# A retention, routing and gated MLP chain: host-transposed q and k, rows filed by expert, a likeliest-first branch

## The chip, the core and the metric

The kernel runs on one core of one Trainium2 chip. The metric is device time in microseconds (us). The kernel before takes 646.27 us, the median of three runs (646.06 to 646.58). One further execution was recorded by the hardware profiler; all rows below come from it.

## The reference

Three stages follow each other. Sizes: 2 batches, 8 heads, 768 positions, head width 64, so 1536 tokens of 512 numbers; 8 experts of inner width 1024; a last MLP of inner width 2048; all float32.

```python
# 1. retention, per batch and head
state = gamma * state + k[t] (outer) v[t];   y[t] = scale * q[t] @ state
# 2. one expert per token, no more than capacity (384) rows in each
e = argmax(x @ w_gate);  gate = softmax(x @ w_gate)[e]
out = gate * relu(x @ w1[e]) @ w2[e]
# 3. MLP over all tokens
h = x @ w_in;  result = (h * sigmoid(h)) @ w_out
```

## The kernel before

**Attention stage.** The tokens are worked off in 12 tiles of 128 (`TILES`). For each tile SyncE's queue loads q, k and v as 128 tokens by 512 numbers, four tiles ahead (`LOADS`). TensorE transposes q and k against the identity (`transpose_qk`, L811), ScalarE copies the transposes out of PSUM (`copy_qkT`, L469 and L470), TensorE forms the scores of the 8 heads (`scores`, L820: contraction over 64 rows, the even heads on array rows 0 to 63, the odd ones on 64 to 127), VectorE masks them (`mask_scores`, L611), and TensorE adds the old state's part (`carry`, L832), updates the state (L838) and adds the part within the tile (`within`, L849). VectorE scales the result to `x_sb` (L620). One tile later x is transposed (L860), the gate logits are formed (L870), VectorE picks the expert (`choose_expert`) and, one tile later again, the place in the expert (`place_rows`, L641 to L651, whose last instruction signals `routed`; the next logits wait for it). Each engine works through a list that is written out in order.

**Filing and gathering.** ScalarE multiplies the tile by its gate weight (`weigh_rows`, L491), SyncE stores it in the DRAM table `token_rows`, and GpSimd scatters the token numbers into the DRAM list `expert_ids` by expert and place (`file_tokens`, L375). A pass over an expert loads 256 numbers of that list (`load_picks`, L300) and lets GpSimd gather the rows by them (`gather_rows`, L404).

**Expert stage.** A pass takes up to 256 rows of one expert; here there are 8 passes. Each float32 operand is split into a high part (ScalarE cast, L498) and a low part (the difference: VectorE L659 for the first weights, GpSimd L383 for the second, L761 for the hidden values). A pass has 8 steps of an `up` and a `down` product (L920, L921). TensorE holds one copy of the pass loop for each of eight widths, and one `If` after the other asks whether its width is the wanted one (L969 to L973). The one that runs here has width 216. At the end of a pass GpSimd adds up the low part of the result (L430), then it gathers the rows of the pass after next, and then it makes the next low weights.

**Last stage.** Three blocks of 512 tokens go through the last MLP (L913 to L915); GpSimd scatters the token order before it (L435) and the result rows in it.

Of the kernel before, what the change touches and what calls it, by code (L numbers as in the profile page):

```python
# [39 lines left out]
NARROW = (176, 192, 200, 208, 216, 224, 240)  # L40
# [7 lines left out]
LOADS = 4  # L48
HBUF = 4
# [15 lines left out]
NO_TOKEN = 65536  # L65
# [23 lines left out]
def build(nc, q, k, v, w_gate, w1, w2, capacity, w_in, w_out, consts, out):  # L89
    ctx = ExitStack()  # L90
    with ctx:
# [7 lines left out]
        token_rows = nc.dram_tensor("token_rows", (TOKENS, DM), F32, kind="Internal").ap()  # L99
        expert_ids = nc.dram_tensor("expert_ids", (EXPERTS * TOKENS, 1), U32, kind="Internal").ap()  # L100
# [62 lines left out]
        no_ids = sb("no_ids", [PART, EXPERTS * TOKENS // PART], U32)  # L163
        pick = sb("pick", [PART, WIDE // PART], U32)
# [6 lines left out]
        with ExitStack() as early:  # L171
            q_in = sb("q_in", [PART, LOADS, DM], on=early)
            k_in = sb("k_in", [PART, LOADS, DM], on=early)
            v_in = sb("v_in", [PART, LOADS, DM], on=early)
            v_dec = sb("v_dec", [PART, 2, DM], on=early)
            qT = sb("qT", [PART, 2, DM], on=early)
            kT = sb("kT", [PART, 2, DM], on=early)
# [3 lines left out]
            x_wt = sb("x_wt", [PART, 2, DM], on=early)  # L181
            xgT = sb("xgT", [PART, DM], on=early)
# [4 lines left out]
        with ExitStack() as early:  # L187
            qk_ps = early.enter_context(nc.psum_tensor("qk_ps", [PART, 2, DM], F32))
# [19 lines left out]
        rows_cleared = sem("rows_cleared")  # L208
        no_ids_set = sem("no_ids_set")
        no_ids_out = sem("no_ids_out")  # L210
        rows_out = [sem("rows_out0"), sem("rows_out1")]
        picks_in = sem("picks_in")
        picks_turn = sem("picks_turn")
        gather_turn = sem("gather_turn")
        qk_in = [sem(f"qk_in{i}") for i in range(LOADS)]
        values_in = [sem(f"values_in{i}") for i in range(LOADS)]
        qkT_ps_done = sem("qkT_ps_done")
        qkT_done = sem("qkT_done")
# [16 lines left out]
        filed = sem("filed")  # L235
        chain = sem("chain")
        table_done = sem("table_done")
# [32 lines left out]
        q_v, k_v, v_v = ([a[i // CHUNKS].rearrange("h (c p) d -> c p h d", p=PART)[i % CHUNKS] for i in range(TILES)]  # L270
                         for a in (q, k, v))
# [6 lines left out]
        def _(sp):  # L278
            def load_qkv(t):
                if t >= LOADS:  # L280
                    sp.wait_ge(y_done, t - LOADS + 1)
                for dst, src, done in ((q_in, q_v, qk_in), (k_in, k_v, qk_in), (v_in, v_v, values_in)):
                    sp.dma_start(dst[:, t % LOADS, :].rearrange("p (h d) -> p h d", h=HEADS), src[t]
                                 ).then_inc(done[t % LOADS], 16)
# [10 lines left out]
            def store_rows(t):  # L295
                sp.wait_ge(x_wt_done, t + 1)
                sp.dma_start(token_rows[PART * t:PART * (t + 1), :], x_wt[:, t % 2, :]).then_inc(rows_out[t % 2], 16)

            def load_picks(row):
                sp.dma_start(pick[:], expert_ids[bass.ds(row, WIDE), :].rearrange("(a p) o -> p (a o)", p=PART),  # L300
                             allow_slow_non_contiguous=True).then_inc(picks_in, 16)
# [10 lines left out]
            for t in range(TILES - 6, TILES):  # L312
                store_rows(t)

            sp.wait_ge(filed, 16 * TILES)
            load_picks(0)
# [3 lines left out]
            with sp.Fori(0, n_more) as p0:  # L320
# [4 lines left out]
                sp.sem_inc(picks_turn, 1)  # L325
                load_picks(row)
# [6 lines left out]
            sp.sem_inc(picks_turn, 1)  # L333
            load_picks(row)
# [18 lines left out]
        def _(pool):  # L353
            nc.gpsimd.memset(no_ids[:], NO_TOKEN).then_inc(no_ids_set, 1)
            nc.gpsimd.memset(rows[:], 0.0).then_inc(rows_cleared, 1)
            nc.gpsimd.memset(state[:], 0.0).then_inc(setup_done, 1)

            def decay_values(t):
                if t == 0:
                    pool.wait_ge(consts_in, 16)  # L360
                pool.wait_ge(values_in[t % LOADS], 16 * (t // LOADS + 1))
                if t >= 2:
# [3 lines left out]
                                        v_in[:, t % LOADS, :].rearrange("p (h d) -> p h d", h=HEADS),  # L366
# [3 lines left out]
            def file_tokens(t):  # L370
# [16 lines left out]
            for t in range(TILES):  # L387
                decay_values(t)
                if t == 0:
                    pool.wait_ge(no_ids_set, 1)  # L390
                    pool.dma_start(expert_ids.rearrange("(p n) o -> p (n o)", p=PART), no_ids[:]
                                   ).then_inc(no_ids_out, 16)
                if t >= 3:
                    file_tokens(t - 3)
                if t >= TILES - LO_AHEAD:
                    split_dn_lo(t - TILES + LO_AHEAD, t - TILES + LO_AHEAD + 1)
            for t in range(TILES - 3, TILES):
                file_tokens(t)
            last_row = pool.to_reg(TOKENS - 1)

            def gather_rows():

                for a in range(WIDE // PART):
                    pool.indirect_dma_start(rows[:, a, :], None, token_rows,  # L404
                                            bass.IndirectOffsetOnAxis(ap=pick[:, a:a + 1], axis=0),
                                            bounds_check=last_row, oob_is_err=False
                                            ).then_inc(rows_in[a], 16)

            pool.wait_ge(rows_cleared, 1)
            for s in rows_out:  # L410
                pool.wait_ge(s, 16 * TILES // 2)
            pool.wait_ge(picks_in, 16)
            gather_rows()
# [3 lines left out]
            with pool.Fori(0, n_pass) as p:  # L417
                pool.wait_ge(picks_in, 16 * p + 32)
                pool.wait_ge(rowsT_done, p + 1)
                pool.sem_inc(gather_turn, 1)  # L420
                gather_rows()
# [40 lines left out]
        def _(act):  # L462
# [4 lines left out]
            def copy_qkT(t):  # L467
                act.wait_ge(qkT_ps_done, t + 1)
                nc.scalar.copy(qT[:, t % 2, :], qk_ps[:, 0, :])  # L469
                nc.scalar.copy(kT[:, t % 2, :], qk_ps[:, 1, :]).then_inc(qkT_done, 1)  # L470

# [15 lines left out]
            def weigh_rows(t):  # L487
                act.wait_ge(routed, t + 1)
                if t >= 2:
                    act.wait_ge(rows_out[t % 2], 16 * (t // 2))  # L490
                nc.scalar.activation(x_wt[:, t % 2, :], x_sb[:, t % 2, :], ACT.Copy,  # L491
# [9 lines left out]
            copy_qkT(0)  # L501
            for t in range(TILES):
# [4 lines left out]
                if t + 1 < TILES:  # L507
                    copy_qkT(t + 1)
# [294 lines left out]
        def _(pe):  # L803
# [78 lines left out]
            for t in range(TILES):  # L882
# [5 lines left out]
                if t + 1 < TILES:  # L888
                    transpose_qk(t + 1)
# [143 lines left out]
```

## Time and profile before

| | |
|---|---|
| median of 3 runs | 646.27 us |
| span of the profiled execution | 648.5 us |
| TensorE busy, mean granted clock | 554.6 us (86%), 0.921 |
| VectorE, ScalarE, GpSimd busy | 380.0, 290.5, 240.3 us |
| moved by DMA | 78.79 MB in 90508 packets, 44151 of them under 512 B |

The profiled execution is 2.2 us longer than the median. Busy shares are means over stages with different limits, so a change is read in its own stage: which wait ends last there. The granted clock is TensorE's, as a share of its full 2.4 GHz; 0.5 is the lower level of 1.2 GHz.

### The profile page before, as it was taken

What the parts mean: (1) busy time and instruction counts of PE and PEld (TensorE: products, weight loads), DVE (VectorE), ACT (ScalarE), POOL (GpSimd) and SP (SyncE); (2) the same over time, 40 slices, a digit from 0 to 9 for tenths busy, and PEclk for the clock granted to TensorE, in tenths of its full rate; (3) what the DMA queues carried; (4) which work ended last, traced back from release to release, by engine and by line L of the source; (5) the groups of instructions that cost most, each with busy time, mean ns of one, the idle gap of its engine ahead of it and who ended that gap; (6) DMA issues with size and microseconds to landing.
All of it is one profiled execution on the core that took longest, in us unless ns stands there. A gap on an engine that the chain in (4) does not pass through costs nothing.

```text
span 648.5 us, 9659 instructions
## 1 busy us (share of the span) xinstructions
PE 554.6 (86%) x3056; PEld 491.4 (76%) x3056; DVE 380.0 (59%) x654; ACT 290.5 (45%) x633; POOL 240.3 (37%) x207
## 2 busy tenths in 40 slices
PE   5999994069797977979778699999799999799994
PEld 4999994059697976969767588888588888688883
DVE  1345456167978889898897155553545543644421
ACT  2344553036574846757467243334433334333321
POOL 2122331143736546365463744222422223322202
PEclk9989896579897989889898699999799999899998
DMA  9668921145446363553635025232331313410001
GB/s 195 144 169 214 207 87 49 27 157 196 139 144 209 99 224 121 194 191 120 219 131 196 2 66 195 84 111 69 126 129 65 129 65 113 146 65 0 0 0 65
DMA packets 90508, 78.79 MB, mean 121 GB/s; under 512 B 44151, under 2 KB 72823, under 8 KB 90480
## 3 DMA queue, kind: packets, MB, share of 16 engines
q1 hardware_dynamic: 86416, 71.32, 36.2%
q0 software_dynamic: 3248, 6.79, 3.4%
q8 instruction: 20, 0.33, 0.2%
q10 hardware_dynamic: 816, 0.29, 0.2%
q14 instruction: 8, 0.07, 0.0%
HBM read 73.18 MB, written 6.35 MB: 123 GB/s over the span
## 4 chain that ended last, share of the span: by engine, by line
PE 74%; issue 12%; DVE 8%; DMA 2%; ACT 2%; POOL 1%; DVEq 0%; POOLq 0%; ACTq 0%; SPq 0%
PE acc_ps L920 7%; PE up_ps L913 7%; PE up_ps L914 7%; PE up_ps L915 7%; PE acc_ps L913 7%; PE acc_ps L914 7%; PE acc_ps L915 7%; PE up_ps L920 5%; DVE w_lo L659 4%; PE sc_ps L820 3%; PE y_ps L849 3%; PE acc_ps L921 3%; PE up_ps L921 2%; PE qk_ps L811 2%; DVE h_two L761 2%
## 5 line engine op out<-in xcount | busy, mean ns | idle before, releaser
L383 POOL TENSOR_TENSOR w_lo<-stage_dn,w_hi 128x512 fp32r<-128x512 f32 x112 | 146.0, 1319 | 199.0 <-ACT w_hi L498 195.7
L659 DVE TENSOR_TENSOR w_lo<-stage_up,w_hi 128x512 fp32r<-128x512 f32 x112 | 135.0, 1206 | 0.0
L920 PE MATMUL acc_ps<-h_two,w_hi 128*128 128x432 f32 x256 | 89.8, 400 | 34.0 <-DVE h_two L761 34.0
L784 DVE TENSOR_TENSOR act_out<-up_ps,act_out 128x512 f32<-128x512 f32 x48 | 33.2, 691 | 125.6 <-ACT act_out L571 125.6
L571 ACT ACTIVATE act_out<-up_ps 128x512 f32<-128x512 f32 x48 | 28.7, 598 | 155.8 <-PE up_ps L915 155.8
L920 PE MATMUL up_ps<-x_two,w_hi 128*128 128x432 f32 x256 | 92.1, 405 | 1.9 <-DVE x_two L733 1.4
L913 PE MATMUL up_ps<-mid_hi,w_lo 128*128 x192 | 77.9, 406 | 15.5 <-issue 8.0
L920 PEld LDWEIGHTS acc_ps<-h_two,w_hi 128*128 128x128 f32 x256 | 51.7, 202 | 40.2 <-POOL w_lo L383 19.8
L914 PE MATMUL up_ps<-mid_lo,w_hi 128*128 x192 | 77.6, 404 | 0.0
L915 PE MATMUL up_ps<-mid_hi,w_hi 128*128 x192 | 77.5, 404 | 0.0
L913 PE MATMUL acc_ps<-w_hi,h_two 128*128 128x512 f32 x192 | 75.0, 390 | 0.0
L914 PE MATMUL acc_ps<-w_lo,h_two 128*128 128x512 f32 x192 | 74.9, 390 | 0.0
L915 PE MATMUL acc_ps<-w_hi,h_two 128*128 128x512 f32 x192 | 74.7, 389 | 0.0
L921 PE MATMUL up_ps<-x_two,w_lo 128*128 128x216 f32 x256 | 71.2, 278 | 0.0
L921 PE MATMUL acc_ps<-h_two,w_lo 128*128 128x216 f32 x256 | 69.6, 272 | 0.0
L498 ACT CAST w_hi<-stage_dn 128x512 fp32r<-128x512 f32 x112 | 69.4, 620 | 0.0
L498 ACT CAST w_hi<-stage_up 128x512 fp32r<-128x512 f32 x112 | 69.2, 618 | 0.0
L792 DVE TENSOR_TENSOR h_two<-act_out,h_two 128x512 fp32r<-128x512 f32 x48 | 61.4, 1278 | 12.2 <-ACT h_two L583 11.9
L761 DVE SCALAR_TENSOR_TENSOR h_two<-act_out,h_two 128x256 fp32r<-128x256 f32 x64 | 54.0, 843 | 11.1 <-ACT h_two L536 10.2
L920 PEld LDWEIGHTS up_ps<-x_two,w_hi 128*128 128x128 f32 x256 | 53.1, 207 | 6.6 <-issue 2.1
L913 PEld LDWEIGHTS up_ps<-mid_hi,w_lo 128*128 128x128 f32 x192 | 37.7, 196 | 23.1 <-issue 15.1
L921 PEld LDWEIGHTS up_ps<-x_two,w_lo 128*128 128x128 f32 x256 | 54.1, 211 | 0.0
(122 smaller groups left out, 845.4 us busy)
## 6 DMA issues: line engine op xcount, KB each, us to landing
stage_up<-w SPq DMA_DIRECT2D x32, 512.0 KB, 3.7
stage_dn<-w SPq DMA_DIRECT2D x32, 512.0 KB, 4.5
stage_up<-w_in SPq DMA_DIRECT2D x24, 512.0 KB, 3.5
stage_dn<-w_out SPq DMA_DIRECT2D x24, 512.0 KB, 4.5
q_in<-q SPq DMA_DIRECT2D x12, 256.0 KB, 5.2
k_in<-k SPq DMA_DIRECT2D x12, 256.0 KB, 5.5
v_in<-v SPq DMA_DIRECT2D x12, 256.0 KB, 5.4
token_rows<-x_wt SPq DMA_DIRECT2D x12, 256.0 KB, 5.2
```

What stands on the lines that cost most here:

```text
L383: nc.gpsimd.tensor_tensor(ring_half(w_lo, ring, half), src, ring_half(w_hi, ring, half).bitcast(F32), ALU.subtract).then_inc(dn_lo_done, 1)
L498: last = nc.scalar.copy(ring_half(w_hi, ring, half), src)
L571: nc.scalar.activation(act_out[:, f % 2, :], up_ps[:, f % 2, :], ACT.Sigmoid).then_inc(sig_done, 1)
L659: nc.vector.tensor_tensor(ring_half(w_lo, ring, half), src, ring_half(w_hi, ring, half).bitcast(F32), ALU.subtract).then_inc(lo_done, 1)
L761: nc.vector.scalar_tensor_tensor(h_two[:, f % HBUF, 1, 0:WIDE], h_sum[:, f % 2, :], 0.0, h_two[:, f % HBUF, 0, 0:WIDE].bitcast(F32), ALU.m ...
L784: nc.vector.tensor_tensor(act_out[:, f % 2, :], up_ps[:, f % 2, :], act_out[:, f % 2, :], ALU.mult).then_inc(silu_done, 1)
L792: nc.vector.tensor_tensor(h_two[:, f % HBUF, 1, :], act_out[:, f % 2, :], h_two[:, f % HBUF, 0, :].bitcast(F32), ALU.subtract).then_inc(h_ ...
L913: mm(dst, lo, mhi, start=first, stop=False)
L914: mm(dst, hi, mlo, start=False, stop=False)
L915: return mm(dst, hi, mhi, start=False, stop=final)
L920: mm(halves[:, :, 0:width], hi, two[:, :, 0:width], start=first, stop=False, skip_group_check=True)
L921: return mm(halves[:, 1, 0:width], lo, two[:, 0, 0:width], start=False, stop=final, skip_group_check=True)
```

## The change

- The host lays q and k out transposed (`qkT`, 128 lanes by 1024 numbers a tile) and k and v by tokens (`kv`, 128 by 1024). TensorE's transposes of q and k and ScalarE's copies of them go; k is now loaded twice.
- The score matmuls take even and odd heads in turn, where before all even ones came first. Both signals to VectorE now come with the last two matmuls.
- `token_rows`, `expert_ids` and the gathers go. GpSimd scatters the weighted rows themselves into `expert_rows` in DRAM, 1536 row places per expert, through three buffers (`FILED`). A pass reads 256 rows in a line with two plain loads on SyncE's queue. So that unfilled places hold zeros, the first 256 of each expert are blanked: 8 transfers of 512 KB, after the loads of the first four tiles.
- The widths become (192, 200, 208, 216, 224, 232, 240) and 256, and TensorE's row of `If`s an If/Else chain that asks for 216 first. The pass count and the width class are ready before the rest of the pass table, with a signal of their own (`passes_done`).

In the tiles of the attention stage, TensorE's list reads so in a middle tile of before (sc_ps scores, rt_ps ranks and logits, xg_ps and qk_ps transposes, y_ps output, st_ps state):

```order
L820 MATMUL sc_ps<-qT,kT 128x128 x8
L876 MATMUL rt_ps<-onehot,before_b 128x8
L877 MATMUL rt_ps<-onehot,ones_b 128x8
L860 MATMUL xg_ps<-ct,x_sb 128x128 x4
L811 MATMUL qk_ps<-ct,q_in 128x128 x4
L811 MATMUL qk_ps<-ct,k_in 128x128 x4
L832 MATMUL y_ps<-state,qT 128x128 x4
L838 MATMUL st_ps<-v_dec,k_in 128x128 x4
L870 MATMUL rt_ps<-gate_w,xgT 128x8 x4
L849 MATMUL y_ps<-v_dec,probs 128x64 x8
```

and so in the changed kernel, the same place of the same engine:

```order
L761 MATMUL sc_ps<-qkT_in 128x128 x8
L819 MATMUL rt_ps<-onehot,before_b 128x8
L820 MATMUL rt_ps<-onehot,ones_b 128x8
L803 MATMUL xg_ps<-ct,x_sb 128x128 x4
L775 MATMUL y_ps<-state,qkT_in 128x128 x4
L781 MATMUL st_ps<-v_dec,kv_in 128x128 x4
L813 MATMUL rt_ps<-gate_w,xgT 128x8 x4
L792 MATMUL y_ps<-v_dec,probs 128x64 x8
```

Eight transposes are gone; all else keeps its place. At the head of the pass loop, GpSimd's list reads so in before (with what each row waits for):

```order
L417 ISA
L419 REGISTER_ALU [waits picks_in]
L404 DMA rows<-token_rows,pick 128x512 [waits rowsT_done]
L404 DMA rows<-token_rows,pick 128x512
L381 ISA
L383 TENSOR_TENSOR w_lo<-stage_dn,w_hi 128x512 [waits hi_done]
L381 REGISTER_ALU
```

and so in the changed kernel:

```order
L377 TENSOR_LOAD passes [waits table_done]
L377 ISA x2
L379 UNCONDITIONAL_BRANCH
L379 ISA
L364 TENSOR_TENSOR w_lo<-stage_dn,w_hi 128x512 [waits hi_done]
L362 REGISTER_ALU
```

The two gathers and their two waits are gone from GpSimd's loop, and the first low weights are its first work. The core of the diff:

```diff
-NARROW = (176, 192, 200, 208, 216, 224, 240)
+NARROW = (192, 200, 208, 216, 224, 232, 240)
+LIKELY = (3, 4, 2, 5, 6, 1, 7, 0)
+FILED = 3
...
-                for dst, src, done in ((q_in, q_v, qk_in), (k_in, k_v, qk_in), (v_in, v_v, values_in)):
-                    sp.dma_start(dst[:, t % LOADS, :].rearrange("p (h d) -> p h d", h=HEADS), src[t]
-                                 ).then_inc(done[t % LOADS], 16)
+                sp.dma_start(qkT_in[:, t % LOADS, :], qkT[t]).then_inc(qk_in[t % LOADS], 16)
+                sp.dma_start(kv_in[:, t % LOADS, :], kv[t]).then_inc(kv_in_done[t % LOADS], 16)
...
+            def load_rows(row):
+                for a in range(WIDE // PART):
+                    sp.dma_start(rows[:, a, :], expert_rows[bass.ds(row + PART * a, PART), :]
+                                 ).then_inc(rows_in[a], 16)
...
-                if t >= 6:
-                    store_rows(t - 6)
+                if t == LOADS - 1:
+                    sp.wait_ge(zeros_set, 1)
+                    for e in range(EXPERTS):
+                        sp.dma_start(expert_rows[TOKENS * e:TOKENS * e + WIDE, :].rearrange("(p r) d -> p r d", p=PART),
+                                     zeros[:].unsqueeze(1).to_broadcast([PART, WIDE // PART, DM])
+                                     ).then_inc(rows_blank, 16)
...
-            sp.wait_ge(filed, 16 * TILES)
-            load_picks(0)
+            for done in rows_out:
+                sp.wait_ge(done, 16 * TILES // FILED)
+            load_rows(0)
...
-                load_picks(row)
+                load_rows(row)
...
+            def file_rows(t):
                 if t == 0:
-                    pool.wait_ge(no_ids_out, 16)
-                pool.wait_ge(routed, t + 1)
-                pool.indirect_dma_start(expert_ids, bass.IndirectOffsetOnAxis(ap=row_at[:, t:t + 1], axis=0),
-                                        token_u[:, t:t + 1], None).then_inc(filed, 16)
+                    pool.wait_ge(rows_blank, 16 * EXPERTS)
+                pool.wait_ge(x_wt_done, t + 1)
+                pool.indirect_dma_start(expert_rows, bass.IndirectOffsetOnAxis(ap=row_at[:, t:t + 1], axis=0),
+                                        x_wt[:, t % FILED, :], None).then_inc(rows_out[t % FILED], 16)
...
             with pool.Fori(0, n_pass) as p:
-                pool.wait_ge(picks_in, 16 * p + 32)
-                pool.wait_ge(rowsT_done, p + 1)
-                pool.sem_inc(gather_turn, 1)
-                gather_rows()
...
             def scores(t):
-                pe.wait_ge(qkT_done, t + 1)
-                for odd in range(2):
-                    r = slice(HD * odd, HD * (odd + 1))
-                    for c in range(DC):
-                        cs = slice(PART * c, PART * (c + 1))
-                        last = mm(sc_ps[:, odd, c, :], kT[r, t % 2, cs], qT[r, t % 2, cs], start=True, stop=True)
-                    last.then_inc(scores_done, 1)
+                pe.wait_ge(qk_in[t % LOADS], 16 * (t // LOADS + 1))
+                for c in range(DC):
+                    for odd in range(2):
+                        r = slice(HD * odd, HD * (odd + 1))
+                        last = mm(sc_ps[:, odd, c, :], qkT_in[r, t % LOADS, DM + PART * c:DM + PART * (c + 1)],
+                                  qkT_in[r, t % LOADS, PART * c:PART * (c + 1)], start=True, stop=True)
+                        if c == DC - 1:
+                            last.then_inc(scores_done, 1)
...
-            pe.wait_ge(table_done, 1)
+            pe.wait_ge(passes_done, 1)
...
-            for n, width in enumerate(NARROW + (WIDE,)):
-                with pe.If(w_class == n):
-                    transpose_rows(0)
-                    with pe.Fori(0, n_pass) as p:
-                        run_pass(p, width)
+            def run_width(left):
+                if len(left) == 1:
+                    run_passes(widths[left[0]])
+                    return
+                with pe.If(w_class == left[0]):
+                    run_passes(widths[left[0]])
+                with pe.Else():
+                    run_width(left[1:])
+
+            run_width(LIKELY)
```

## Rows read from the trace of the kernel before

**Rows 1.** Busy time by stage: stretch, length, engines with instruction counts, granted clock, DMA.

```profile
18.86:100.66 81.80, 81.80 (x730) 79.59 (x730) 42.83 (x186) 36.20 (x84) 23.87 (x23) 0.96 0.65 159
133.68:354.10 220.42, 185.96 (x1088) 175.08 (x1088) 190.61 (x241) 136.50 (x332) 116.81 (x94) 0.91 0.52 172
374.00:648.50 274.50, 257.90 (x1116) 212.12 (x1114) 127.92 (x142) 101.31 (x184) 76.20 (x61) 0.97 0.24 84
```

**Rows 2.** Chain of waits, fifth tile: start us, length us, what.

```profile
43.07 1.64 PE sc_ps L820 x16
...
45.34 0.87 PE qk_ps L811 x8
46.21 0.89 PE y_ps L832 x8
...
48.00 0.79 PE rt_ps L870 x8
48.79 1.83 PE y_ps L849 x16
```

**Rows 3.** TensorE's L820 alone, one tile, in stretches: length, busy, (x) instructions.

```profile
50.55:51.10 0.55, 0.54 (x4) 1.00 1.03 387
51.10:51.55 0.45, 0.45 (x10) 1.00 0.80 285
```

**Rows 4.** Timeline of VectorE in that tile: the end of place_rows.

```profile
53.81 0.21 DVE L651 SCALAR_TENSOR_TENSOR weight<-pos,cap_f,inv 128x1 f32<-128x1 f32 x1
```

**Rows 5.** Chain of waits, first tile.

```profile
1.26 5.43 DMA k_in<-k
...
9.92 3.09 PE sc_ps L820 x16
...
14.91 1.71 PE st_ps L838 x8
16.62 2.24 PE y_ps L849 x16
```

**Rows 6.** Busy time in a stretch of full queues; the last number is GB/s.

```profile
32.00:34.00 2.00, 2.00 (x18) 1.93 (x19) 1.06 (x8) 1.09 (x4) 0.00 (x0) 1.00 1.01 358
```

**Rows 7.** Timeline from the last tile's routing to the first rows.

```profile
110.02 0.21 DVE L651 SCALAR_TENSOR_TENSOR weight<-pos,cap_f,inv 128x1 f32<-128x1 f32 x1
...
110.27 0.72 ACT L491 ACTIVATE x_wt<-x_sb,weight 128x512 f32<-128x512 f32 x1 [1.60 <-DVE weight L651]
...
130.32 1.96 PE L907 MATMUL tp_ps<-ct,rows 128*128 128x128 f32 x8 [21.20 <-issue]
```

**Rows 8.** DMA issues of two stretches: count, size, us from issue to landing.

```profile
token_rows<-x_wt SPq DMA_DIRECT2D x3, 256.0 KB, 2.9
...
out<-out_sb,block_ids POOLq DMA_INDIRECT x8, 2.7
```

**Rows 9.** Timeline of GpSimd, VectorE and TensorE at the head of a pass.

```profile
246.20 2.54 POOL L430 TENSOR_TENSOR mid_lo<-out_sb 128x512 f32 x2 [5.08 <-DVE out_sb L774]
...
251.52 6.21 POOL L383 TENSOR_TENSOR w_lo<-stage_dn,w_hi 128x512 fp32r<-128x512 f32 x5
...
247.58 1.72 DVE L659 TENSOR_TENSOR w_lo<-stage_up,w_hi 128x512 fp32r<-128x512 f32 x1
251.20 7.08 DVE L659 TENSOR_TENSOR w_lo<-stage_up,w_hi 128x512 fp32r<-128x512 f32 x1
...
258.76 0.43 PE L920 MATMUL acc_ps<-h_two,w_hi 128*128 128x432 f32 x1 [3.74 <-DVE h_two L761]
```

**Rows 10.** The same pass, TensorE alone, after its wait: granted clock behind the count.

```profile
259.76:263.05 3.29, 3.29 (x14) 0.52 1.00 330
```

**Rows 11.** Timeline of VectorE and GpSimd in the last stage: seven low weights in line.

```profile
386.09 1.84 DVE L659 TENSOR_TENSOR w_lo<-stage_up,w_hi 128x512 fp32r<-128x512 f32 x1
387.34 1.74 POOL L383 TENSOR_TENSOR w_lo<-stage_dn,w_hi 128x512 fp32r<-128x512 f32 x1
```

**Rows 12.** Timeline: VectorE in the first pass; TensorE and GpSimd after the last.

```profile
138.10 4.57 DVE L761 SCALAR_TENSOR_TENSOR h_two<-act_out,h_two 128x256 fp32r<-128x256 f32 x1 [0.33 <-ACT h_two L536]
360.66 0.79 PE L913 MATMUL up_ps<-mid_hi,w_lo 128*128 x1 [6.56 <-issue]
383.58 2.54 POOL L383 TENSOR_TENSOR w_lo<-stage_dn,w_hi 128x512 fp32r<-128x512 f32 x2 [2.98 <-DMA ids<-sorted_ids]
```

More of the change, by code:

```diff
@@ L64 @@
 C_COLS = C_WIDTH + len(NARROW)
-NO_TOKEN = 65536
 def constants():
@@ L86, in constants, with build @@
     return np.concatenate(parts, axis=1).astype(np.float32)
-def build(nc, q, k, v, w_gate, w1, w2, capacity, w_in, w_out, consts, out):
+def build(nc, qkT, kv, w_gate, w1, w2, capacity, w_in, w_out, consts, out):
     ctx = ExitStack()
@@ L397, in _ @@
             for t in range(TILES - 3, TILES):
[L398 to L412, printed above, removed]
-            gather_rows()
+                file_rows(t)
             pool.wait_ge(table_done, 1)
@@ L680, in _ @@
             n_e = seen[:, TILES % 2, :]
-            link(nc.vector.tensor_copy(pre[:, 0, ZP:], n_e))
-            nc.vector.tensor_tensor(over[:], n_e.unsqueeze(2).to_broadcast([PART, EXPERTS, NTHR]),
-                                    ct[:, C_THR:C_THR + NTHR].unsqueeze(1).to_broadcast([PART, EXPERTS, NTHR]),
-                                    ALU.is_gt)
+            nc.vector.tensor_copy(pre[:, 0, ZP:], n_e)
+            link(nc.vector.tensor_tensor(over[:], n_e.unsqueeze(2).to_broadcast([PART, EXPERTS, NTHR]),
+                                         ct[:, C_THR:C_THR + NTHR].unsqueeze(1).to_broadcast([PART, EXPERTS, NTHR]),
+                                         ALU.is_gt))
+            nc.vector.reduce_max(most[:], n_e, AX.X)
+            link(nc.vector.reduce_sum(prs[:, 0, ZP:], over[:], AX.X))
+            nc.vector.tensor_tensor(above[:], most[:].to_broadcast([PART, len(NARROW)]),
+                                    ct[:, C_WIDTH:C_WIDTH + len(NARROW)], ALU.is_gt)
+            for i, s in enumerate((1, 2, 4)):
+                if i == 1:
+                    with nc.allow_low_precision("small whole numbers"):
+                        nc.vector.reduce_sum(passes[:, 2:3], above[:], AX.X)
+                link(nc.vector.tensor_tensor(prs[:, i + 1, ZP:], prs[:, i, ZP:], prs[:, i, ZP - s:ZP + EXPERTS - s],
+                                             ALU.add))
+            nc.vector.tensor_copy(passes[:, 0:1], prs[:, 3, ZP + EXPERTS - 1:])
+            nc.vector.tensor_scalar(passes[:, 1:2], prs[:, 3, ZP + EXPERTS - 1:], -1.0, None, ALU.add
+                                    ).then_inc(passes_done, 1)
             for i, s in enumerate((1, 2, 4)):
@@ L723, in _ @@
             nc.vector.scalar_tensor_tensor(table[:, :, 1], pass_e[:], float(TOKENS), r0[:], ALU.mult, ALU.add)
-            with nc.allow_low_precision("small whole numbers"):
-                nc.vector.reduce_sum(passes[:, 2:3], above[:], AX.X)
             nc.vector.tensor_tensor(table[:, :, 2], vals[:, 1, :], r0[:], ALU.add).then_inc(table_done, 1)
@@ L831, in carry @@
                         cs = slice(PART * c, PART * (c + 1))
-                        mm(y_ps[:, cs], qT[:, t % 2, cs], state[:, c, :], start=(c == 0), stop=False,
+                        mm(y_ps[:, cs], qkT_in[:, t % LOADS, cs], state[:, c, :], start=(c == 0), stop=False,
                            skip_group_check=True)
@@ L1020, with lanes, tokens @@
     nc = bacc.Bacc("TRN2", target_bir_lowering=False, num_devices=1)
+    def lanes(a):
+        a = np.asarray(a).reshape(BATCH, DC, 2, CHUNKS, PART, HD)
+        return a.transpose(0, 3, 2, 5, 1, 4).reshape(TILES, PART, DM)
+    def tokens(a):
+        a = np.asarray(a).reshape(BATCH, HEADS, CHUNKS, PART, HD)
+        return a.transpose(0, 2, 3, 1, 4).reshape(TILES, PART, DM)
     arrays = {
-        "q": q, "k": k, "v": v, "w_gate": moe_w_gate, "w1": moe_w1, "w2": moe_w2,
+        "qkT": np.concatenate([lanes(q), lanes(k)], axis=2),
+        "kv": np.concatenate([tokens(k), tokens(v)], axis=2),
+        "w_gate": moe_w_gate, "w1": moe_w1, "w2": moe_w2,
         "capacity": np.asarray(moe_capacity).reshape(1, 1).view(np.int32),
```

102 lines of the change are left out of this document (24 added, 78 removed).

## Prediction

> **What bounds the kernel now.** I read the busy time by stage first, then the chain of waits inside a tile, then the single engines where that chain says "issue" or names VectorE. Four places come out.
>
> In the attention stage TensorE is busy for all of 81.80 us while no other engine reaches 43 us [rows 1]: here a matmul removed is time won, until another wait takes its place. Between the last tile's routing, which ends at 110.02 + 0.21 = 110.23, and the first matmul on rows at 130.32 TensorE does nothing for 20.1 us [rows 7]. In the expert stage no engine is full: TensorE 186 of 220 us, VectorE 191 [rows 1]. One pass shows why: GpSimd adds up the last result until 248.74, gathers rows until about 251.5, and then makes five low weights in one run of 6.21 us; a VectorE instruction that takes 0.68 us elsewhere begins at 251.20 and takes 7.08, so it ends only after that run, and TensorE waits 3.74 us for it [rows 9]. After the wait 14 matmuls go at 0.52 of the clock [rows 10]. The last stage is TensorE's again (257.90 of 274.50 us, rows 1), and the change leaves it alone behind its start.
>
> **The change part by part.** The sum is taken off the profiled span of 648.5 us and, since that is 2.2 us above the median of the runs, off the median of 646.27 as well.
>
> *Tiles.* A middle tile lasts from 43.07 to 50.63 (48.79 + 1.83), 7.56 us: scores 1.64, two small ranks, the x transpose, q and k transposes 0.87, old state 0.89, new state 0.89, logits 0.79, within 1.83 [rows 2]. The 0.87 goes. The scores are 16 records in 1.64 us. Their first 0.55 us hold 4, and the next 0.45 us, where the even heads' last and the odd heads' first matmuls meet, touch 10 [rows 3]: the two halves of the array already work side by side there. With even and odd heads in turn they would do so all along: 8 pairs at about 0.11 us and a first one that takes 0.1 longer, 0.98 us, so 0.66 less. That would leave 6.03 us. But the logits wait for VectorE's place_rows, which ends at 53.81 + 0.21 = 54.02 in a tile that began at 50.63, 3.39 us into it [rows 4]; the masks begin about 0.1 later, since both signals now come at the end. So the logits start 3.55 us in, and a tile takes 3.55 + 0.79 + 1.83 = 6.15: 1.4 less. Eight of the eleven tiles after the first are such; two lack the old or the new state and last 6.66 now, so win 0.5; the last wins 0.6. Together 12.8. Bounds: if mixed heads run one after another, VectorE's chain is 0.65 later, a middle tile takes 6.87, and the sum is 5.3; with no wait for the routing it is 14. ScalarE loses two copies a tile, hidden under TensorE: nothing.
>
> *First tile.* Before, k lands at 6.69, and transposes and copies delay the first scores to 9.92; within ends at 18.86 [rows 5]. After, scores need only the 512 KB of qkT. A transfer of 256 KB on an idle queue lands in 2.9 us [rows 8], the 0.26 MB of constants beside it and the other 256 KB cost 1.5 us at 358 GB/s [rows 6], so from 0.78 I get 5.2. Scores take half of 3.09 and 0.2, to 7.0; kv has landed by about 6.7, the decayed v by 7.7; new state 1.71 and within 2.24 [rows 5], with a clock that may rise later: 12.2. Gain 6.7, bounds 5 and 7.3.
>
> *Bytes.* The stage's transfers grow from some 17 to 24.4 MB: tiles 12.6 (k twice), blanks 4.2, weights 4.2, rows 3.1, constants 0.3. All sixteen engines full have moved 358 GB/s [rows 6]. In front of the fifth tile's load stand the four first loads and all blanks, 9.7 MB with its own: 27.1 us after about 2.3, so it lands at 29.4, and the fifth tile begins at 12.2 + 3 x 6.15 = 30.6. It is hidden with 1.2 us to spare; I cost it at nothing, and where that cover is gone it is a rival. GpSimd's scatter of the first tile waits for the blanks, and the fifth tile's decay of v is queued behind it on GpSimd; TensorE needs that 2.5 us into the fifth tile.
>
> *From routing to rows.* Before: 20.1 us for token numbers, list, gather, and then TensorE's four failed branches. After: routing at 110.23 on the old clock, the weighted rows at 110.99 [rows 7], GpSimd's scatter from 111.2, landed after 2.7 (the same 128 rows of 2 KB at the kernel's end, rows 8) to twice that, I take 3.4: 114.6. Then two loads of 256 KB on SyncE's queue, 2.9 and half a microsecond for the second [rows 8]: 118.1. TensorE can begin with the first half at 117.7. Its own way is shorter: the pass count is ready some 2 us after the routing, and the branch for 216 is the first, so nothing is jumped over. Against 130.32: 12.5, bounds 8 and 13.
>
> *First pass.* VectorE's hidden value waits from 138.10 to 142.67 through a gather and three low weights [rows 12]. Without the gather GpSimd is ahead and makes one low weight of 1.25 us there, so the value comes at about 139.4: 3.2. The half clock that follows costs 1.5 more, and with no long idle I let it go: 4.7.
>
> *Seven further passes.* The 2.6 us of gathers leave GpSimd's list, so its run of low weights starts at 248.8. What counts is how VectorE stands against it. In the last stage, with seven low weights in line and no gather, a VectorE instruction waits for one of GpSimd's and then goes, and GpSimd's next takes 1.74 instead of 1.27 [rows 11]: they alternate. Only behind a gather does VectorE wait for a whole run, in rows 9, in six more passes like it, and in rows 12. So I retime the pass with alternation. Low weight of step 3 at 249.30 as before [rows 9]; the first hidden value waits for GpSimd's low weight to 250.5 and ends at 250.9, where it now ends at 249.63; the second at 254.35, where TensorE would want it at 253.6; from the third on TensorE finds all ready. TensorE has been idle from 249.10 to 249.87 and from 254.87 to 258.76 in this pass, 4.66 us; after, 249.10 to 251.1 and 0.95 more, 2.95. That is 1.7. The half clock of 3.29 us costs another 1.6 [rows 10]; it came after an idle time of 3.89, and I let it go for two of 2.0 and 0.95. 3.3 a pass, 23.1 in seven. Bounds: 0.35 a pass (2.4) if VectorE stays shut out, 6.2 (44) if all idle went. The plain loads on SyncE's queue stand in front of the weights for the pass after next, which have ten microseconds to spare.
>
> The Trainium skill (SBUF — State Buffer, section "Who interferes with whom") says that GpSimd and a VectorE instruction with two SBUF inputs share a port pair under an exclusive lock, and that the second to issue blocks until the first finishes. By that rule a wait is one instruction, with or without a gather, and the passes would win nothing from alternation: the sum would be 23.1 lower. The trace agrees in rows 11 and not in rows 9, and the measurement decides.
>
> *After the last pass.* TensorE ends at 354.10 and begins the last stage at 360.66 [rows 12], past three failed branches, 2.2 us each. One jump past the other copies stays: 4.4 won. GpSimd's low weights of that stage begin at 383.58, bound to its own chain of scatters, and the first is wanted 5.2 us after it is ready, so more than 5.2 can't be won; the lower bound is 0.
>
> The sum: 12.8 + 6.7 + 12.5 + 4.7 + 23.1 + 4.4 = 64.2, so 584.3 in a profiled execution and 582 as a median.
>
> **The rivals.** *VectorE stays shut out.* If a full GpSimd list and not the gather is what shuts VectorE out, it waits from 247.58 through the result's sums and three low weights, to 252.5; TensorE stands still for 4.4 us in one piece, and the half clock stays. For it: the two always come together before the last stage. Against it: rows 11. 0.35 a pass: 603.
>
> *The clock falls all the same* after 2.0 us of idle time; no row shows an idle time between 0.8 and 3.7 at full clock. 1.6 a pass less: 593.
>
> *Scores one after another*, 7.5 less: 590. Against it: rows 3.
>
> *The queues are late.* The blanks and the second k fill the transfer engines in the attention stage. At the 218 GB/s that the 256-byte packets of the first loads reached, 24.4 MB take 112 us, the stage ends some 33 us later than I forecast, and the time is 615; a smaller shortfall gives 585 to 600. On the other side, slower than now, it ends where the stage loses all 64 us: at under 171 GB/s, 24.4 MB in 143 us. For it: loads, scatters and blanks share the sixteen engines, and GpSimd's scatters have to wait for the blanks. Against it: 358 GB/s with packets of 1 and 2 KB.
>
> **How the numbers follow.** Forecast 0.50; shut out 0.13; clock 0.16; scores 0.08; queues 0.13, of which 0.03 under 171 GB/s. The range of the forecast alone is 572 to 592. For 8 in 10 I go up to 608, which takes in the first three rivals and the milder half of the fourth, and down to 568, half of the way from the forecast to passes without the idle time. Faster or slower by 0.2% (1.3 us) is about what a measurement of this kernel can tell from no change. Slower needs the last rival's far end, 0.03; within 0.2% is 0.01; faster 0.96.
>
> **What would show it.** Scores of a tile in about 1.0 us, tiles of 6.1 to 6.2, fifth tile without a wait for its load; first matmul on rows about 7.5 us after the last routing; in the passes no VectorE instruction over about 1.8 us, TensorE idle for about 2 us and then 1 us near each pass's head, granted clock near 1, passes about 23.9 us apart where they are 27.2 now; last stage some 2 us after the last pass. I am wrong if low weights of 5 us and more remain on VectorE without any gather, or if the tiles wait for transfers.

## The result, and the profile after

The changed kernel takes 590.46 us, the median of 4 runs (588.20 to 591.79), where the kernel before takes 646.42: a ratio of 0.911 (0.908 to 0.914). Forecast were 582 us and a range of 568 to 608. In this document an execution more than 1.5% above the fastest of its kernel counts in a median and a spread, but not in a ratio. The profiled execution has a span of 590.0 us, so the gain can be laid out by stretches against 648.5:

| stretch | before, us | after, us | gain | forecast |
|---|---|---|---|---|
| to the end of the first tile | 18.86 | 11.03 | 7.8 | 6.7 |
| the other eleven tiles | 81.80 | 78.03 | 3.8 | 12.8 |
| from there to the first matmul on rows | 29.66 | 16.65 | 13.0 | 12.5 |
| expert stage and the way out of it | 230.34 | 197.64 | 32.7 | 32.2 |
| last stage | 287.84 | 286.65 | 1.2 | 0 |
| sum | 648.5 | 590.0 | 58.5 | 64.2 |

All stretches but one came within 1.2 us; the tiles gave 9.0 less than forecast. The busy time by stage (columns as in rows 1: stretch, length, then busy time with instruction count of TensorE, its weight loads, VectorE, ScalarE and GpSimd, granted clock, DMA share, GB/s), first the eleven tiles, the passes and the last stage, then single tiles and two single passes:

```profile
11.03:89.06 78.03, 73.35 (x651) 69.84 (x651) 43.55 (x187) 25.56 (x64) 24.11 (x23) 0.89 0.71 264
109.47:300.28 190.81, 176.82 (x1088) 166.66 (x1088) 175.24 (x241) 138.16 (x332) 111.78 (x77) 0.96 0.60 204
316.00:590.00 274.00, 261.25 (x1112) 210.60 (x1110) 125.12 (x141) 100.17 (x183) 80.42 (x64) 0.98 0.24 84
...
11.03:19.25 8.22, 6.16 (x61) 5.90 (x61) 2.97 (x11) 1.71 (x5) 1.76 (x2) 1.00 0.99 370
19.25:25.66 6.41, 6.38 (x64) 6.03 (x63) 3.88 (x18) 2.33 (x6) 1.04 (x1) 1.00 1.06 407
25.66:33.37 7.71, 7.71 (x64) 7.42 (x63) 3.89 (x18) 2.32 (x6) 2.18 (x2) 0.78 1.04 404
...
67.38:76.68 9.30, 7.72 (x64) 7.32 (x63) 5.43 (x19) 4.25 (x10) 4.45 (x5) 0.85 0.13 46
76.68:84.63 7.95, 7.95 (x64) 7.66 (x63) 4.49 (x19) 2.32 (x6) 2.10 (x2) 0.75 0.09 33
...
157.75:181.38 23.63, 21.43 (x138) 20.01 (x137) 22.30 (x31) 17.53 (x44) 14.93 (x10) 1.00 0.61 207
181.38:205.67 24.29, 22.55 (x138) 21.45 (x137) 21.96 (x31) 17.22 (x44) 13.88 (x10) 0.93 0.56 194
```

The 100% of rows 1 is gone: in the tiles TensorE now has 4.7 us of idle time, and its clock stands at 0.89 where it stood at 0.96. A tile at full clock takes 6.40 us (7.56 before, rows 2); five of the ten tiles between the first and the last ran partly at 0.5.

The chain of waits shows what sets a tile (start us, length us, what), in the second tile and from the fifth tile to the sixth:

```profile
1.70 11.72 DMA cap_i<-capacity
13.42 0.02 issue
13.44 0.15 DVE cap_f L618
13.60 0.61 DVE x_sb L570
14.21 0.04 issue
14.25 0.66 PE xg_ps L803 x4
...
33.44 1.09 PE sc_ps L761 x16
...
36.98 1.03 PE rt_ps L813 x8
38.01 1.83 PE y_ps L792 x16
39.84 1.14 PE sc_ps L761 x16
40.99 1.27 DVE probs L561 x2
...
43.03 0.22 DVE weight L601
43.25 0.14 issue
43.39 1.03 PE rt_ps L813 x8
```

The logits start 3.6 us into a tile (33.37 to 36.98, 39.77 to 43.39), when VectorE's `weight` is there, as forecast from rows 4. In the second tile VectorE stood until 13.42 before an instruction that converts the capacity: 512 bytes that land 11.7 us after their issue (5.4 before), while the larger first loads and the blanks are under way. TensorE waited 2.06 us for that.

From routing to rows (timeline; answers to rows 7):

```profile
98.41 0.21 DVE L601 SCALAR_TENSOR_TENSOR weight<-pos,cap_f,inv 128x1 f32<-128x1 f32 x1
98.66 0.72 ACT L444 ACTIVATE x_wt<-x_sb,weight 128x512 f32<-128x512 f32 x1 [1.60 <-DVE weight L601]
99.66 0.96 POOL L356 DMA_INDIRECT expert_rows<-x_wt,row_at  x1 [3.69 <-ACT x_wt L444]
102.46 6.67 SPq L283 DMA_DIRECT2D rows<-expert_rows  x4
105.71 2.35 PE L847 MATMUL tp_ps<-ct,rows 128*128 128x128 f32 x8 [8.20 <-DMA rows<-expert_rows]
```

7.1 us in place of 20.1, and TensorE waits for the rows themselves, no longer for "issue" (time in which the profile shows nothing that the engine waits for). The head of a pass (timelines; answers to rows 9):

```profile
158.09 2.54 POOL L388 TENSOR_TENSOR mid_lo<-out_sb 128x512 f32 x2 [5.10 <-DVE out_sb L724]
160.58 6.27 POOL L364 TENSOR_TENSOR w_lo<-stage_dn,w_hi 128x512 fp32r<-128x512 f32 x4
...
159.45 1.72 DVE L609 TENSOR_TENSOR w_lo<-stage_up,w_hi 128x512 fp32r<-128x512 f32 x1
161.10 1.48 DVE L711 SCALAR_TENSOR_TENSOR h_two<-act_out,h_two 128x256 fp32r<-128x256 f32 x1
...
162.82 0.46 PE L860 MATMUL acc_ps<-h_two,w_hi 128*128 128x432 f32 x1 [1.68 <-DVE h_two L711]
```

No gather, and no VectorE instruction of 7 us: GpSimd's low weights take 1.57 each (four in 6.27) where five took 6.21 in rows 9 (1.24 each), so the two engines take turns. TensorE's longest wait is 1.68 us where it was 3.74. The passes stand 23.92 us apart (mean of the seven distances): four of 23.6 and three of 24.3. Before, five stood 27.2 apart, but the first two 28.57 and 27.95, a mean of 27.50; those two in the profile before:

```profile
162.18:190.75 28.57, 24.16 (x138) 22.69 (x137) 24.00 (x31) 17.23 (x44) 14.91 (x12) 0.88 0.49 160
190.75:218.70 27.95, 23.57 (x138) 22.16 (x137) 24.02 (x31) 17.22 (x43) 14.92 (x12) 0.88 0.49 162
```

### The profile page after: what moved, and what is told of

Same layout as the page of the kernel before. It is cut to its first block, busy times and chain, and to the rows that moved or that the text cites. A ratio compares the mean times of both kernels' runs of the same rounds, so it can differ in the third digit from the quotient of the medians.

```text
span 590.0 us, 9391 instructions
## 1 busy us (share of the span) xinstructions
PE 536.1 (91%) x2960; PEld 467.1 (79%) x2960; DVE 362.8 (61%) x654; ACT 279.2 (47%) x609; POOL 234.9 (40%) x187
## 4 chain that ended last, share of the span: by engine, by line
PE 72%; DVE 14%; issue 6%; DMA 3%; ACT 2%; DVEq 1%; POOL 0%; POOLq 0%; ACTq 0%; SPq 0%
PE up_ps L853 8%; PE up_ps L854 8%; PE up_ps L855 8%; PE acc_ps L853 7%; PE acc_ps L854 7%; PE acc_ps L855 7%; PE acc_ps L860 6%; DVE h_two L711 5%; DVE w_lo L609 5%; PE up_ps L860 4%; PE y_ps L792 4%; PE acc_ps L861 3%; PE sc_ps L761 2%; PE rt_ps L813 2%; DMA cap_i<-capacity 2%
## 5 line engine op out<-in xcount | busy, mean ns | idle before, releaser
L364 POOL TENSOR_TENSOR w_lo<-stage_dn,w_hi 128x512 fp32r<-128x512 f32 x112 | 161.9, 1456 | 183.4 <-ACT w_hi L451 175.6
L609 DVE TENSOR_TENSOR w_lo<-stage_up,w_hi 128x512 fp32r<-128x512 f32 x112 | 112.3, 1003 | 0.0
L860 PE MATMUL acc_ps<-h_two,w_hi 128*128 128x432 f32 x256 | 86.7, 388 | 13.5 <-DVE h_two L711 13.0
L860 PE MATMUL up_ps<-x_two,w_hi 128*128 128x432 f32 x256 | 86.7, 387 | 1.9 <-DVE x_two L684 1.4
L711 DVE SCALAR_TENSOR_TENSOR h_two<-act_out,h_two 128x256 fp32r<-128x256 f32 x64 | 66.2, 1034 | 7.1 <-ACT h_two L486 7.0
L861 PE MATMUL up_ps<-x_two,w_lo 128*128 128x216 f32 x256 | 68.4, 267 | 0.0
L742 DVE TENSOR_TENSOR h_two<-act_out,h_two 128x512 fp32r<-128x512 f32 x48 | 58.8, 1224 | 11.9 <-ACT h_two L533 11.8
L860 PEld LDWEIGHTS acc_ps<-h_two,w_hi 128*128 128x128 f32 x256 | 49.4, 193 | 19.4 <-issue 15.2
L860 PEld LDWEIGHTS up_ps<-x_two,w_hi 128*128 128x128 f32 x256 | 50.5, 197 | 6.2 <-issue 2.1
L861 PEld LDWEIGHTS up_ps<-x_two,w_lo 128*128 128x128 f32 x256 | 51.0, 199 | 0.0
```

Of the source, the lines that this page charges most:

```text
L364: nc.gpsimd.tensor_tensor(ring_half(w_lo, ring, half), src, ring_half(w_hi, ring, half).bitcast(F32), ALU.subtract).then_inc(dn_lo_done, 1)
L609: nc.vector.tensor_tensor(ring_half(w_lo, ring, half), src, ring_half(w_hi, ring, half).bitcast(F32), ALU.subtract).then_inc(lo_done, 1)
L711: nc.vector.scalar_tensor_tensor(h_two[:, f % HBUF, 1, 0:WIDE], h_sum[:, f % 2, :], 0.0, h_two[:, f % HBUF, 0, 0:WIDE].bitcast(F32), ALU.m ...
L742: nc.vector.tensor_tensor(h_two[:, f % HBUF, 1, :], act_out[:, f % 2, :], h_two[:, f % HBUF, 0, :].bitcast(F32), ALU.subtract).then_inc(h_ ...
L860: mm(halves[:, :, 0:width], hi, two[:, :, 0:width], start=first, stop=False, skip_group_check=True)
L861: return mm(halves[:, 1, 0:width], lo, two[:, 0, 0:width], start=False, stop=final, skip_group_check=True)
```

## The experiments

Twelve kernels were run; each ratio is against the kernel before on the same chip, with its 95% interval.

**Is it the gather that shuts VectorE out?** Two gathers, two plain subtractions of about the same length, and two gathers elsewhere were put into GpSimd's loop.

```diff
+                for a in range(WIDE // PART):      # gather_back
+                    pool.indirect_dma_start(spare[:, a, :], None, w_out, bass.IndirectOffsetOnAxis(ap=token_u[:, a:a + 1], axis=0)
+                                            ).then_inc(spare_in, 16)
...
+                for a in range(2):                 # pool_filled, in the same place
+                    nc.gpsimd.tensor_tensor(spare[:, a, :], ct[:, 0:DM], ct[:, 0:DM], ALU.subtract)
                 for f in range(STEPS1):
                     split_dn_lo(f + LO_AHEAD, STEPS1 * p + f + LO_AHEAD + 1)
+                    if f == 5:                     # gather_late: the two gathers here alone
...
```

> The changed kernel (590.0 us span, passes 23.6 to 24.3 us apart, longest VectorE instruction in a pass 1.7 us) with two idle row gathers put back on GpSimd ahead of each pass's low weights, 128 rows of 2 KB each into a tile that nothing reads. Theory 1, a gather in front of a run of low weights shuts VectorE out for the whole run: VectorE instructions of 5 us and more at the head of the passes, passes about 27 us apart, 610 to 616 us. Theory 2, a gather only makes GpSimd late and the two engines go on alternating: no VectorE instruction over 2 us, passes under 25 us, 592 to 600 us.

> The changed kernel with two idle subtractions of 128x512 on GpSimd in the place where the gathers stood (about 2.6 us, into a tile that nothing reads). Theory 1, it is the gather that shuts VectorE out: VectorE and GpSimd alternate, no VectorE instruction over 2 us, a pass 1 us longer, about 598 us (592 to 603). Theory 2, it is GpSimd's full list, begun 2.6 us late, that costs VectorE its turn: waits of 5 us as in the kernel before, about 612 us, the same as with the gathers.

> The changed kernel with two idle row gathers in GpSimd's list as before, but behind the low weight of step 5, where GpSimd has caught up and makes one low weight at a time. Theory 1, VectorE is shut out for the run of low weights behind a gather, so it is the place that costs: no VectorE instruction over 3.5 us, 590 to 597 us. Theory 2, a gather costs wherever it stands: 610 us and more.

Measured: 616.3 us, 0.948 (0.942 to 0.955), with the gathers; 591.5, 0.911 (0.906 to 0.916), with the subtractions; 593.8, 0.917 (0.913 to 0.920), with the gathers late. Timelines of GpSimd and VectorE with the gathers at the head of a pass:

```profile
172.38 1.23 POOL L390 DMA_INDIRECT spare<-w_out,token_u  x1
173.92 0.96 POOL L390 DMA_INDIRECT spare<-w_out,token_u  x1 [0.30 <-issue]
174.90 6.20 POOL L367 TENSOR_TENSOR w_lo<-stage_dn,w_hi 128x512 fp32r<-128x512 f32 x5
...
174.64 7.01 DVE L622 TENSOR_TENSOR w_lo<-stage_up,w_hi 128x512 fp32r<-128x512 f32 x1
...
182.13 0.43 PE L873 MATMUL acc_ps<-h_two,w_hi 128*128 128x432 f32 x1 [3.61 <-DVE h_two L724]
```

and late in a pass:

```profile
146.93 0.68 DVE L623 TENSOR_TENSOR w_lo<-stage_up,w_hi 128x512 fp32r<-128x512 f32 x1
...
148.51 3.38 DVE L623 TENSOR_TENSOR w_lo<-stage_up,w_hi 128x512 fp32r<-128x512 f32 x1
...
146.54 0.96 POOL L395 DMA_INDIRECT spare<-w_out,token_u  x1 [0.15 <-issue]
147.81 0.96 POOL L395 DMA_INDIRECT spare<-w_out,token_u  x1 [0.30 <-issue]
148.79 2.53 POOL L367 TENSOR_TENSOR w_lo<-stage_dn,w_hi 128x512 fp32r<-128x512 f32 x2
```

One pass of each kernel (columns as above), first with the gathers, then with the subtractions, then with the gathers late:

```profile
169.36:196.46 27.10, 22.83 (x138) 21.48 (x137) 23.95 (x31) 17.25 (x44) 14.81 (x12) 0.94 0.57 196
159.12:183.75 24.63, 21.91 (x138) 20.02 (x137) 23.28 (x31) 17.43 (x44) 17.13 (x12) 1.00 0.55 190
156.56:181.22 24.66, 22.82 (x138) 21.47 (x137) 21.94 (x31) 17.23 (x44) 16.25 (x12) 0.93 0.63 213
```

Theory 1 holds three times. A VectorE instruction that starts in a gather's last moment ends only when the run of low weights behind it has ended, five or two of them; one that runs beside the gather alone takes its 0.68 us. With the gathers late this comes in six of the eight passes; in the other two no VectorE instruction starts just there, and none takes over 2 us. Work of the same length without a gather shuts nobody out (no VectorE instruction over 2 us), but it is not free: the passes stand 24.6 us apart where an undisturbed pass of the changed kernel takes 23.6, the 1 us that theory 1 had. The times hide that, since the spread of four runs (588.6 to 596.9) is as large. The gathers late cost about as much, 24.5, the gathers at the head 3.5 us a pass.

**What are the branches worth?** The changed kernel with the old row of Ifs, and the kernel before with the chain alone.

```diff
-            run_width(LIKELY)                      # old_ifs; before_chain the other way round
+            for n, width in enumerate(widths):
+                with pe.If(w_class == n):
+                    run_passes(width)
```

> The changed kernel with the row of eight Ifs in ascending order in place of the chain; 216 is the fourth of them. Theory 1, each failed branch costs TensorE 2.2 to 3 us: three before the first rows, which the rows' own arrival at 105.7 hides for all but 1.5 to 4 us, and four behind the last pass, about 8.8 us where TensorE now waits 3.1 us for GpSimd's sum; together 4 to 9 us more, about 597. Theory 2, the way of the rows and GpSimd's chain set both places anyway: within 1.5 us of the changed kernel.

> The kernel before with the If/Else chain alone (216 first). Theory 1, the gains of the chain and of the plain rows stand side by side: the gathered rows land at 121.1, TensorE takes them there, 9.2 us earlier, and behind the last pass 4.2 us go: 633 us. Theory 2, the chain is worth what the changed kernel lost without it, 16.7 us: 630 us. Theory 3, TensorE waited for the pass table and not for its branches: 642 us.

Measured: 607.1 us, 0.937 (0.933 to 0.940), and 634.0, 0.979 (0.975 to 0.982). TensorE's waits with the row of Ifs put back (us in total, times, longest us):

```profile
PE tp_ps L847 <- issue: 15.4, 1, 15.4
PE up_ps L853 <- issue: 13.1, 1, 13.1
```

Theory 1 was right in kind and half too small: behind the last pass TensorE stands 13.1 us with four failed Ifs to go through, 3.3 for each (6.56 with three before, 2.2 for each, rows 12), and the first rows are taken 7.2 us after they have landed. In the kernel before, the chain alone gave 12.9 us (646.9 on that chip), as theory 1 of that run had it, and the gathered rows are waited for instead. So 17 of the 56 us need the chain in the changed kernel.

**Why did the tiles give so little?** Half clock is read here from TensorE's granted clock in stretches of half a microsecond through the tiles. It sums to 6.8 us in both profiles of the stage before (this kernel and the one with the chain alone), and to between 10.2 and 23.9 us in eight profiles of the changed stage. Even heads first, as before; then the eight transposes as idle work; then the changed kernel once more:

```diff
-                for c in range(DC):                # even_first
-                    for odd in range(2):
+                for odd in range(2):
+                    for c in range(DC):
...
                     transpose_x(t - 1)             # idle_transposes
+                for i in range(2):
+                    for c in range(DC):
+                        nc.tensor.transpose(qk_ps[:, i, cs], qkT_in[:, t % LOADS, ...], ident)
```

> The changed kernel with the score matmuls in the old order, all even heads and then all odd ones. In the changed kernel the 16 records take 1.09 us at full clock and the clock falls to half five times in the attention stage. Theory 1, pairs of mixed heads run side by side and the order alone makes them: scores 1.6 us and more, tiles about 6.95 us, 6 us more; if the paired matmuls are also what makes the clock fall, it falls only twice, as in the kernel before, and 3.7 of these come back: about 592. Theory 2, the clock falls for another reason: still four or five falls, about 596. Theory 3, the order does nothing: 590.

> The changed kernel with the 8 transposes of q and k put back into TensorE's list of each tile, into a PSUM tile that nothing reads (no copies, no waits on them). At full clock a tile is to take 7.1 us in place of 6.4, 8 us in twelve tiles. The question is the half clock of the attention stage: 6.8 us in two profiles of the kernel before, 11 to 24 us in five of the changed stage. Theory 1, the half clock comes of what TensorE's list holds (products of two operands alone, with no transposes between them): back to about 7 us, and 3 to 5 us of the 8 come back, 594 us. Theory 2, it comes of the transfers beside it (24.4 MB in place of 17): still 11 us and more, 598 us.

> The changed kernel itself, on the chip of the other runs of this call: 590 us (588 to 592), passes of 23.6 and 24.3 us, half clock in the attention stage for somewhere between 11 and 24 us, as in the profiled runs of the kernels that share that stage.

Measured: 594.3 us, 0.916 (0.913 to 0.920), with even heads first: scores of 1.71 us, tiles of 6.69, and 23.9 us of half clock, so the pairs of heads do run side by side and are not what lowers the clock. With the idle transposes 589.8 us, 0.911 (0.907 to 0.915); the kernel again 590.0 (584.2 to 593.8), 0.907 (0.901 to 0.912). The eleven tiles with the transposes, and one of them (columns as above):

```profile
12.78:90.10 77.32, 75.97 (x740) 73.26 (x739) 44.22 (x187) 25.57 (x64) 23.41 (x22) 0.98 0.71 261
20.33:27.34 7.01, 7.01 (x72) 6.82 (x71) 3.88 (x18) 2.32 (x6) 1.04 (x1) 1.00 1.05 410
```

A tile is 0.6 us longer, 6.6 in eleven, yet counted from the program's start the twelve tiles end at 90.1, where they end at 89.1 and 89.4 in the two profiles of the changed kernel: the half clock falls to 3.4 us. Theory 1 is right in kind, though the time is under what either theory had. The transfers and the other matmuls are the same, so the transfers alone don't make the half clock, and what TensorE's list holds seems to move it. That rests on one profile and four times (589.0 to 590.8, where the kernel run again spread over 9.7 us); what in the transposes does it stays open.

**Does a better order of VectorE's list help?** In some steps of a pass the hidden value goes ahead of the next weights on ScalarE and VectorE; two kernels also move the capacity's conversion two tiles later.

```diff
-                    if f < STEPS1 - 1:
+                    if f < STEPS1 - 1 and f not in steps:   # (0,), (0, 1) or 0 to 6
                         split_lo(f + LO_AHEAD, ...)
                     dve.wait_ge(h_hi_done, STEPS1 * p + f + 1)
                     nc.vector.scalar_tensor_tensor(h_two[:, f % HBUF, 1, 0:WIDE], ...)
+                    if f in steps:
+                        split_lo(f + LO_AHEAD, ...)
...
-                if t == 0:                         # best1, best2
+                if t == 2:
                     dve.wait_ge(gate_in, 32)
```

> The changed kernel with two edits. The capacity's conversion on VectorE, which waited for a load of 512 bytes until 13.42 us, stands two tiles later: the second tile is to lose its 2.06 us wait. And in step 0 of a pass ScalarE and VectorE make the hidden value before the next weights' parts: VectorE's low weight of 1.7 us and its hidden value of 1.5 us stand now in TensorE's wait at the head of each pass. Theory 1, it is their order that costs: no wait over 0.5 us at the head, no half clock in the passes, about 22.7 us a pass in place of 23.9, 12 us less in all: 578 us. Theory 2, VectorE is full in a pass (22.3 of 23.6 us busy) and the wait only moves: passes stay at 23.6 and more, 588 us.

> As the kernel with the two edits, with the hidden value first in step 1 too. Theory 1: the head is already free with step 0 alone, so within 1.5 us of that kernel. Theory 2: VectorE's low weight of step 1 is the next to stand in TensorE's way, so 0.5 us a pass or 4 us less than that kernel.

> The changed kernel with the hidden value first in steps 0 and 1 of a pass, and the capacity's conversion left in its old place. In the kernel with both edits the passes came 23.2 us apart, but the first two tiles ended 3 us later, since TensorE's matmuls stayed at half pace until about 18 us where the changed kernel's reach full pace at about 10. Theory 1, that late rise belongs to the earlier conversion: passes 23.2 us apart, second tile's end at about 19, about 582 us and 1 to 2 us less than with both edits. Theory 2, the rise falls early or late by chance: the time lies within the spread of the kernel with both edits, 579 to 588 us.

> As before, with the hidden value first in steps 0 to 6. Theory 1, each step moved takes one VectorE instruction out of a hidden value's way, as step 1 did (0.4 us a pass): passes 22.5 us and less, 576 us. Theory 2, VectorE is full behind step 1 and only the order changes: passes 23.2 us, within 1.5 us of the kernel with two steps moved; if ScalarE's casts come too late, slower than that.

| kernel | median, us | ratio | pass, us |
|---|---|---|---|
| step 0 and conversion | 587.4 | 0.907 (0.904 to 0.910) | 23.6 |
| steps 0, 1 and conversion | 582.7 | 0.898 (0.894 to 0.902) | 23.2 |
| steps 0, 1 | 586.9 | 0.905 (0.902 to 0.909) | 23.2 |
| steps 0 to 6 | 580.0 | 0.898 (0.893 to 0.902) | 22.9 |

Step 0 alone gave what theory 2 of that run said, about 588 us and passes still of 23.6; with step 1 they are 0.4 us shorter. The last has the shortest passes and the lowest time: 580.0 us beside 590.0 for the changed kernel run again, and by the ratios (0.898 and 0.907, intervals that just overlap) 6 us less. Most of that is what the passes give, 22.87 us apart in place of 23.63 in that profile of the changed kernel. Two of its passes:

```profile
132.17:155.03 22.86, 21.36 (x138) 20.01 (x137) 16.33 (x31) 17.18 (x44) 13.90 (x10) 1.00 0.60 206
155.03:177.90 22.87, 21.45 (x138) 20.02 (x137) 16.38 (x31) 17.20 (x44) 13.90 (x10) 1.00 0.61 207
```

VectorE's busy time falls to 16.4 us a pass with the same 31 instructions, where the changed kernel has 22.3 in 23.63. So VectorE was not full, and theory 2 of step 0 had its numbers right for a reason that does not hold: some 6 us of VectorE's busy time were waits for GpSimd inside its instructions. Theory 1 of the last run, with passes of 22.5 us and less, is right in kind and too large.

Moving the conversion did take the 2.06 us wait away, and shows no clear gain: in the profiles of both kernels that move it TensorE reached full pace only at about 19 us, not at about 9. The changed kernel, run again, does the same without the edit, and so does the kernel with steps 0 and 1 alone (the first tile's within in TensorE's timeline; the granted clock reads 1.00 in both stretches, so the sums of half clock above leave this out). In the first profile:

```profile
9.21 1.90 PE L792 MATMUL y_ps<-v_dec,probs 128*128 128x64 f32 x16
```

and in the second:

```profile
9.68 3.52 PE L792 MATMUL y_ps<-v_dec,probs 128*128 128x64 f32 x16
```

So theory 2 of that run holds, the rise is early or late by chance, and what the conversion's place is worth stays open: the two kernels that differ in it alone have intervals that just touch.

## Why the prediction was right, and where it failed

**Tiles: the step that failed**, 3.8 us for 12.8. "A tile takes 3.55 + 0.79 + 1.83 = 6.15" (the sum is 6.17) is 6.40: the start of the logits was right (3.6), but behind a wait they and the within matmuls take 0.88 and 1.91 to the next start; that is 2.5 in ten tiles. The half clock cost about 6.1 us in five tiles (7.71 against 6.41 in the row above) and 3.2 in two before: 2.9 more. The sum took the clock of the profile before as given and had a clock rival only for the passes. The capacity's load cost 1.8 (8.22 against 6.41), which I had not looked at, since its 5.4 us were hidden before. And in the tile at 67.38 the logits wait 1.58 us for VectorE, which there also makes a low weight. 2.5 + 2.9 + 1.8 + 1.6 = 8.8 of the 9.0.

**First tile**, 7.8 for 6.7: scores at 5.45 (forecast 5.2), pace up at about 9 in this profile, at about 19 in another. That the gain is so near is in part luck. qkT had landed at about 4.8; the scores waited for the conversion of a constant, which the forecast had beside them and not in their way:

```profile
5.45 2.08 PE L761 MATMUL sc_ps<-qkT_in 64*128 64x128 f32 x16 [5.45 <-DVE before_b L555]
```

And where the pace rose late, in the kernel run again, the first tile ended at 13.1, a gain of 5.7, and the wait of the second tile was hidden by it; the end of all tiles is 0.3 us apart.

**Bytes.** The transfer engines are full until 46 us, at about 400 GB/s and above the 358 I took for full; the fifth tile began without a wait for its load. The queues did come late once, for 512 bytes.

**Routing to rows**, 13.0 for 12.5, by the path forecast. The failed branches are dearer than the 2.2 us I read from rows 12, which touched no term here, since the rows come after TensorE's own way.

**Passes.** 23.92 us apart for 23.9, and 25.1 us in seven for 23.1: alternation held, and the gather is what shut VectorE out, now shown by putting it back. The 2.0 more are the first two distances of before, 28.6 and 28.0, since I had read the 27.2 of a later pass for all. That 23.9 was met so closely is luck in part, as the clock shows. The rival that the clock falls all the same is half right: in three of seven passes it did, 24.3 us in place of 23.6, and in the kernel run again in none. I had VectorE's first low weight hidden; it is TensorE's wait at the head that the reordered kernels shorten. The first pass gave 4.1 for 4.7.

The Trainium skill (SBUF — State Buffer, "Who interferes with whom") has the second instruction blocked until the first finishes. The trace after agrees: 1.72 us for an instruction of 0.68 beside GpSimd's. The runs with gathers don't: 3.38 and 7.01 us, through two and five instructions.

**The way out**, 3.5 for 4.4: 3.07 us of idle time are left, now a wait for GpSimd's sum of the last result.

The forecast's sign, and its size within 9 us, came of the two places where a wait was traced to what ends last there; the miss came of the stage where busy time was taken for time that can be won.

## What to carry to other kernels

Keep gathers off GpSimd right ahead of a run of its two-input work while VectorE has such work too: give them to plain DMA, or put them where GpSimd works one instruction at a time, which here cost about 1 us a pass in place of 3.5. Before an engine is called full, compare what its instructions last there with what they last alone: VectorE's 22.3 of 23.6 us held 6 of waiting, and another order freed them. Where TensorE fills a stage, a matmul taken out is won only as far as the next wait and the granted clock allow; idle matmuls put back in their place show how far.

## What was not expected of the hardware

TensorE's clock fell to half also where TensorE had been busy without a break, as in the tile at 25.66 and the one before it; one stage had between 10.2 and 23.9 us of it from profile to profile, and the one profile with eight idle transposes a tile had 3.4. TensorE also went at half pace until about 19 us in four profiles while the granted clock read 1.00. Going through failed Ifs around a pass loop took TensorE 13.1 us for four and 6.56 for three. And a load of 512 bytes took 11.7 us to land beside full queues.
